# Attention into two expert stages: the order of the sums' round trip, and v loaded in its own layout

**Profiler page.** One profiled execution on the slowest core, in us unless ns is written; L12 is line 12 of the kernel. 1 busy time (PEld: TensorE's weight loads), 2 busy tenths in 40 slices (PEclk: granted clock), 3 DMA queues, 4 the chain that ended last, 5 costly groups with the idle time before them and its releaser, 6 DMA issues.

```text
span 828.6 us, 12920 instructions
## 1 busy us (share of the span) xinstructions
PE 758.7 (92%) x3991; PEld 663.6 (80%) x3992; DVE 497.3 (60%) x787; ACT 350.1 (42%) x651; POOL 162.7 (20%) x181
## 2 busy tenths in 40 slices
PE   1999999999899999999999991599999999999993
PEld 1777787878689999999999990478888888888882
DVE  8688898998488675849484638432212574444261
ACT  2566776768562624344351300241121554334240
POOL 2244454444210000000010000202212212212201
PEclk9999999999999999999999995599999999999997
DMA  4466666544100010010100012487110066241000
GB/s 130 130 191 185 191 192 184 168 144 117 30 9 1 1 39 1 1 39 1 39 1 38 1 39 78 130 288 255 39 37 30 38 230 241 80 187 37 26 13 9
DMA packets 52802, 74.30 MB, mean 90 GB/s; under 512 B 30061, under 2 KB 30221, under 8 KB 52753
## 3 DMA queue, kind: packets, MB, share of 16 engines
q1 hardware_dynamic: 49152, 64.23, 24.2%
q0 software_dynamic: 3600, 9.44, 3.3%
HBM read 65.30 MB, written 10.56 MB: 92 GB/s over the span
## 4 chain that ended last, share of the span: by engine, by line
PE 78%; DVE 10%; DMA 4%; SPq 2%; issue 2%; POOL 1%; ACT 1%; POOLq 0%; DVEq 0%; ACTq 0%
PE ps L664 19%; PE ps L665 19%; PE ps L666 19%; PE ps L615 7%; PE ps L593 3%; PE ps L773 2%; PE ps L594 2%; PE ps L654 2%; PE ps L568 2%; DMA inv<-inv_scratch 2%; DVE hi L1015 1%; DVE sig L1160 1%; DMA we_raw<-w 1%; PE ps L746 1%; PE ps L571 1%
## 5 line engine op out<-in xcount | busy, mean ns | idle before, releaser
L615 PE MATMUL ps<-pT,v_sb 128*128 128x320 f32 (+4 forms) x448 | 116.3, 384 | 0.0
L615 PEld LDWEIGHTS ps<-pT,v_sb 128*128 128x128 f32 (+1 forms) x448 | 78.7, 199 | 20.2 <-issue 8.7
L664 PE MATMUL ps<-we_hi,hT_hi 128*128 x176 | 72.1, 410 | 3.4 <-DVE hT_lo L1340 3.4
L664 PE MATMUL ps<-we_hi,xgT_hi 128*128 x176 | 72.6, 412 | 2.2 <-DVE xgT_lo L1334 2.2
L665 PE MATMUL ps<-we_lo,xgT_hi 128*128 x176 | 70.4, 400 | 0.0
L666 PE MATMUL ps<-we_hi,xgT_lo 128*128 x176 | 70.2, 399 | 0.0
L665 PE MATMUL ps<-we_lo,hT_hi 128*128 x176 | 70.2, 399 | 0.0
L666 PE MATMUL ps<-we_hi,hT_lo 128*128 x176 | 70.0, 398 | 0.0
L965 ACT ACTIVATE hT_hi<-ps 128x1024 fp32r<-128x1024 f32 x22 | 22.6, 1025 | 109.8 <-PE ps L773 109.8
L797 ACT ACTIVATE pT<-ps 128x256 f32<-128x256 f32 (+2 forms) x192 | 63.9, 389 | 11.5 <-PE ps L594 9.6
L993 DVE TENSOR_REDUCE negm<-ps 128x1 fp32r<-128x128 f32 (+3 forms) x128 | 57.5, 482 | 17.7 <-PE ps L568 17.7
(11 more groups left out here) (198 smaller groups left out, 1653.4 us busy)
## 6 DMA issues: line engine op xcount, KB each, us to landing
we_raw<-w SPq DMA_DIRECT2D x12, 2048.0 KB, 9.5
qk_raw<-qkT SPq DMA_DIRECT2D x32, 576.0 KB, 4.1
v_sb<-v SPq DMA_DIRECT2D x32, 160.0 KB, 3.1
inv<-inv_scratch SPq DMA_DIRECT2D x32, 144.0 KB, 3.0
y_scratch<-ytok SPq DMA_DIRECT2D x6, 768.0 KB, 3.4
wm_raw<-w_k SPq DMA_DIRECT2D x8, 256.0 KB, 3.7
wm_raw<-w_v SPq DMA_DIRECT2D x8, 256.0 KB, 3.3
wm_raw<-w_r SPq DMA_DIRECT2D x4, 256.0 KB, 3.6
```

The source lines that it names most:

```text
L615: last = mm(ps[:, OUTB + half, q0 - 256 * half:q1 - 256 * half], v_sb[0:rows, j % 2, c, cols], pT[0:rows, i % 2, at + q0:at + q1], start=( ...
L664: mm(dst, a_hi, b_hi, start=(k == 0), stop=False)
```

**Timings so far.**

| | us |
|---|---|
| time, median of 3 | 827.38 |
| profiled execution, its own time | 830.44 |
| its span | 828.6 |
| PE busy | 758.7 (92%) |
| DVE busy | 497.3 (60%) |
| ACT busy | 350.1 (42%) |
| POOL busy | 162.7 (20%) |

**Computes.**

```python
def _attn_ref(q, k, v):
    scores = 1.0 / np.sqrt(D) * np.matmul(q, k.transpose(0, 1, 3, 2))
    scores = np.where(block_i >= block_j, scores, -1000000000.0)   # blocks of 64 positions
    scores = scores - np.max(scores, axis=-1, keepdims=True)
    attn = np.exp(scores)
    attn = attn / (np.sum(attn, axis=-1, keepdims=True) + 1e-09)
    return np.matmul(attn, v)

x = attn_out.transpose(0, 2, 1, 3).reshape(B, S, H * D)
x = _moe_ref(x, mu_k, mu_r, w_k, w_v, w_r)     # mixes with the previous token, relu^2, sigmoid gate
return _moe2_ref(x, w_gate, w_local, w1, w2)   # one of 8 experts for each token
```

**Change tried.** On SP, load_inv of head i-2 now comes straight behind spread_sums of head i-1, and load_qk of head i+4 comes behind it and no longer first in the turn. On DVE, invert of head i-1 moves from the end of the turn to between the reductions of groups 1 and 2 of head i+2. v comes in as it is, (heads, 576, 64), where the host used to pad it to 640 rows and to lay it out by partitions; each head is loaded by two DMAs, 512 rows and then 64, where it was one.

```diff
-    NHEAD, _, _, S = qkT.shape
-    DH = qkT.shape[1] // 2
+    NHEAD, S, DH = v.shape
...
                 for h in range(2):
-                    sp.dma_start(v_sb[:, j % 2, :, 2 * h * DH:(2 * h + 1) * DH],
-                                 v[2 * j + h:2 * j + h + 1].rearrange("a p (c d) -> (a p) c d", d=DH)).then_inc(
-                        v_loaded[j % 2], 16)
+                    cols = slice(2 * h * DH, (2 * h + 1) * DH)
+                    vh = v[2 * j + h:2 * j + h + 1].rearrange("a s d -> (a s) d")
+                    sp.dma_start(v_sb[:, j % 2, 0:CH - 1, cols],
+                                 vh[0:(CH - 1) * P].rearrange("(c p) d -> p c d", p=P)).then_inc(v_loaded[j % 2], 16)
+                    sp.dma_start(v_sb[0:TAIL, j % 2, CH - 1, cols], vh[(CH - 1) * P:S]).then_inc(v_loaded[j % 2], 16)
...
             for i in range(SLOTS):
-                if i + 4 < NHEAD:
-                    load_qk(i + 4)
                 if 2 <= i < NHEAD + 2:
                     store_inv(i - 2)
                 if i + 1 < NHEAD:
                     load_row(i + 1)
                 if 1 <= i < NHEAD + 1:
                     spread_sums(i - 1)
+                if 2 <= i < NHEAD + 2:
+                    load_inv(i - 2)
+                if i + 4 < NHEAD:
+                    load_qk(i + 4)
                 if i % 2 == 0 and i + 2 < NHEAD:
                     load_v(i // 2 + 1)
                 if i < WMLP // WLOAD:
                     load_wm(i)
-                if 2 <= i < NHEAD + 2:
-                    load_inv(i - 2)
...
-                    pe.wait_ge(v_loaded[j % 2], 32 * (j // 2) + 32)
+                    pe.wait_ge(v_loaded[j % 2], 64 * (j // 2) + 64)
...
                 if i + 2 < NHEAD:
                     head_reduce(i + 2, 1)
+                if i:
+                    invert(i - 1)
                 if i + 2 < NHEAD:
                     head_reduce(i + 2, 2)
                     head_reduce(i + 2, 3)
...
                     split_wm_lo(i - WFIRST, WPIECE if i < NHEAD - 2 else WLAST)
-                if i:
-                    invert(i - 1)
...
-    tail = np.zeros((B * H, -S % P, D), v.dtype)
-    vp = np.concatenate([v.reshape(B * H, S, D), tail], axis=1).reshape(B * H, -1, P, D).transpose(0, 2, 1, 3)
...
-        vp.reshape(B * H, P, -1), moe_mu_k.reshape(-1, P).T, moe_mu_r.reshape(-1, P).T, moe_w_k, moe_w_v, moe_w_r,
+        v.reshape(B * H, S, D), moe_mu_k.reshape(-1, P).T, moe_mu_r.reshape(-1, P).T, moe_w_k, moe_w_v, moe_w_r,
```

**Forecast.** The prediction took TensorE (PE) to bound attention, narrowly, with the changed loop closing through DVE: 20 us for the reciprocal's wait against 8 us of stalls won back made +12 us, so 839 us, range 820 to 855.

**After the run.** The kernel now needs 1.5% more time.

The changed kernel took 840.81 us (median of 4, 837.20 to 843.97) against 828.37 us, a ratio of 1.0147 with a 95% interval of 1.0098 to 1.0198: slower by 12.4 us. The profiled execution took 839.89 us, with a span of 838.1 us.

The account below looks back on a forecast made before the run.

Parts of the forecast that it names:

- the term for the reciprocal: Attention, DVE: waiting for the spread idles DVE 1.4 us a head; 0.7 us remains after slack, x 29 = 20 us.
- the slack of 0.7 us a head: Attention, DVE: with PE busy 39.79 of 40 us and DVE 34.67, DVE has some 0.7 us a head to spare.
- The loop through the reciprocal: Attention: loop cast, row store, spread, reciprocal, reductions, splits, next cast closes through DVE alone, costing 20 us.
- The gain of 8 us: Attention: inverse sums stored and fetched ahead of qk shrink POOL's and ACT's waits; about 8 us of PE stalls could return.
- The v issues end just before the next row store: SyncE in attention: doubled v issues, 0.64 us each, fill SyncE but end before its next row store; smaller pieces cost nothing more.
- The strongest other side: Attention: spread lands in 1.7 us, DVE loses long splits, only stalls go: 820 us; faster by over 0.5% had 0.25.
- After attention nothing changes: Stages after attention: the prediction claimed no change in their time.

**Why the direction and the size were right and the cause was not.**

**The main cause is the place of the fetch in SyncE's turn, ahead of the loads that are ready.** The fetch of the inverse sums must wait for their store to land in DRAM (3.5 us median after the change). SyncE issues in order, so the qk load, the v loads, the weights and then the next store of sums all go out after it, and the next landing begins only then. Landing 3.5 us, fetch 0.55, qk 0.6, weights 0.6 and v 1.1 (2.2 in every second turn) make about 6.4 us a turn; the row stores of heads 3 to 21 follow each other at 6.63 us, where it was 6.29 before. That landing made 42.1% of the path that ended last between 30 and 165 us, mostly through SyncE alone, and in part through DVE's cast, which waits for the late qk (20.5 us between 30 and 210 us; none before). With the fetch alone put back at the end of the turn the kernel took 832.70 us in place of 840.81, and with the reciprocal late in both, 831.61 in place of 839.07: 8.1 and 7.5 us, or 6.9 and 7.0 us of the 12.4 when each kernel is counted from the old one timed beside it. Which of the loads behind the fetch matters most is read from the path and was not isolated. The Trainium skill, "DMA: Bandwidth & Descriptors", section "Anatomy of one DMA — SWDGE (gpsimd) path", says that the DMA engines themselves don't wait on semaphores and that such a wait sits on the issuing sequencer before dispatch; the trace agrees, with SyncE issuing nothing from 151.59 to 154.23 us while the next load was ready to go.

**Where the prediction failed: the term for the reciprocal.** It said that DVE would idle 1.4 us a head at the reciprocal, waiting for the spread (the DMA that lays the sums over 64 partitions), and that 0.7 us of it, 20 us in all, would reach the end. The idle time came: 1.4 us a head with the fetch last, 1.2 us in the changed kernel. Its price did not. In the kernel before, with the reciprocal alone moved, it was 19.6 us: 847.20 against 827.64 us. In the changed kernel the same move comes to 1 to 2 us, which can't be told from noise: 840.81 against 839.07 us with the fetch ahead of qk, 832.70 against 831.61 with it last, overlapping intervals both times. So the wrong number was the slack of 0.7 us a head, taken from the old pace and the old order of DMAs. Two things differ in the new order; neither was isolated. With qk behind the spread, the spread goes out and lands sooner: in the turns looked at 0.86 us from the row cast to its issue where it was 1.20 us with qk first, and a median landing of 1.8 us against 2.5 us (both with the reciprocal early and the fetch last). And DVE, standing idle while POOL works, has fewer long splits afterwards: with the fetch last, moving the reciprocal early took its busy time between 24 and 206 us from 160.89 to 136.64 us, 24.3 us less, while it waited 39.8 us for the spread. The loop through the reciprocal was not absent: between 165 and 210 us the spread has 24.2% of the changed kernel's path. But with the reciprocal late the kernel is no faster beyond noise, since the wait of the fetch remains.

**The step left out.** The prediction saw that the fetch moves ahead of the qk load and counted only what that brings to POOL. It never placed the fetch's own wait, which SyncE also had before (23.4 us in the same stretch), but there after the qk load of its turn, so that it did not delay that load. Adding up a turn of SyncE in the new order would have shown it: in the kernel before the store took 3.7 us to land, and with the fetch and the loads issued behind it a turn comes to over 6 us, where PE took 5.94 a head.

**The gain of 8 us did not show.** POOL's wait for the fetched sums fell from 76.9 to 59.2 us between 30 and 210 us and ACT's for POOL vanished, as forecast, but PE's busy time between 100 and 140 us fell too, from 38.52 to 36.79 us. The late qk made new waits instead: ACT waits 13.1 us for it, and POOL's wait for DVE's cast rose from 21.1 to 47.0 us. No run has the gain alone, so its size stays open.

**The total was right by luck.** The sum was +20 for the reciprocal and -8 for the gain. Measured are 1 to 2 us for the first, nothing visible for the second, about 7 us for the fetch, which was not in the sum, and 4.4 us that no run explains. That these come to some 12.4 us, where the sum said +12, is chance.

**"The v issues end just before the next row store" was not so.** Where v is loaded, the row cast ended at 148.92 us and its store was issued at 150.26, and the store of the sums, ready at 146.16, was issued at 149.66. This pushes the landing that the fetch waits for. The issues of v are part of the path too: their two lines have 11% of it between 30 and 165 us. Their price stays open: with v as before the kernel took 836.95 us (833.83 to 844.54), which covers the 840.81.

**The strongest other side** (DVE loses its long splits, the wait fits into its slack, and 820 us come out) was half right: DVE did lose long splits, and the reciprocal cost little, but the fetch took the place and the 8 us of stalls did not come back.

**After attention nothing changes** held: 604.2 us before, 602.6 us after.

**Open.** About 4.4 us remain with both moves undone (fetch last, reciprocal late) but qk behind the spread and v in four loads (831.61 against 827.20 us, ratio 1.004 to 1.0084). In that kernel ACT waits 39.8 us for POOL, whose sums are fetched behind the qk, v and weight traffic; neither this nor the v loads was separated.

**What to carry to other kernels.**

Before moving a DMA ahead in an in-order issue queue, write down what it waits for, and what then stands behind it: here the load that waited for another transfer's landing belonged behind the loads that were ready. Then add up one turn of the queue, waits included, and set it beside the time a head of the engine that bounds the stage. Price each move in the new order, not in the old one; the loop that cost 19.6 us in one order of transfers cost 1 to 2 us in another, within the noise. Read the path over the whole stage: here it went through one wait up to 165 us and through another behind that. And when a forecast comes out right, undo its blamed move alone: here that gave back 1.7 us of 12.4, within the noise.

**What the runs showed of the hardware.**

A DVE split took up to 3.3 times as long while POOL worked. The split of the weights (L1028, 128x384, both inputs in SBUF) took 0.54 us alone and 1.77 us at 150.26 us in the kernel with the fetch last and the reciprocal late, under a POOL instruction that began at 149.71. Of 23 such splits there, 12 overlapped POOL and took 1.76 to 1.78 us; with the reciprocal early one of 23 did so, and the mean fell from 1181 to 596 ns. The Trainium skill, "GPSIMD Engine Reference", section "Specifications", lists the SBUF interfaces as shared with VectorE, with contention for DVE instructions that have two SBUF inputs; the trace agrees for these splits. What it adds: DVE waited 39.8 us more and the kernel took 1.1 us more, with 24.3 us less of busy time on DVE, so a wait was in good part paid back by shorter instructions.

A 2.2 KB DMA took from 1.6 us to land (with the fetch last and the reciprocal late) to 4.5 us in the changed kernel, between 60 and 200 us. The store of 4.50 us was issued at 149.66, within 3.5 us of a 576 KB load, the four v loads and a weights load on the same queue. Here that landing, and not its bytes, was the cost.
